# The reciprocal of an MLP's activation in a PSUM bank of its own, with three banks instead of four for the first sums

### What does this kernel compute?

```python
def _moe_ref(x, w_in, w_out):                 # first layer
    h = x @ w_in
    sp = np.where(h > 20.0, h, np.log1p(np.exp(np.minimum(h, 20.0))))
    g = h * np.tanh(sp)
    return (g @ w_out).astype(np.float32)

def _moe2_ref(x, w_in, w_out, a, b):          # second layer
    h = x @ w_in
    h2 = h * h
    h3 = h2 * h
    P = a[0] + a[1] * h + a[2] * h2 + a[3] * h3
    Q = 1.0 + np.abs(b[0]) * np.abs(h) + np.abs(b[1]) * h2
    g = P / (Q + 1e-06)
    return (g @ w_out).astype(np.float32)
```

### Which lines change?

The reciprocal is written to a PSUM bank instead of back to `t_d`, and the product reads it there. That bank is bank 2 through the first layer and the second layer's first chunk; the hidden sums have banks 7, 0 and 1 until then, in the order `HID`. From the second layer's second chunk on the hidden sums have the four banks 7, 0, 1 and 2, and the reciprocal is in bank 6, which the second layer's outputs don't use. The waits follow: hidden sums wait for the tile that had the bank last, which is three tiles back as a rule, and two for tile 15 and for tile 1 of a later chunk.

```diff
@@ -48,6 +48,7 @@
 W_FROM = 2
 LAG = 4
 READ_AT = 2
+HID = (0, 1, 2) * 4 + (0, 1, 2, 1)
 WRES = 6
 OT = HALF // P
 AWAY = 3
@@ -132,8 +133,19 @@
         g_lo = sb("g_lo", [P, 4, HALF], F32R, mlp)
         w_b = sb("w_b", [P, FT - WRES, 4, 512], F32R, mlp)
         bank = [ps(f"bank{i}", [512], mlp) for i in range(8)]
-        hid = [bank[i] for i in (7, 0, 1, 2)]
         acc = bank[3:7]
+
+        def narrow(layer, c):
+
+            return layer == 0 or opening(c)
+
+        def hid(layer, c, f):
+
+            return bank[(7, 0, 1)[HID[f]] if narrow(layer, c) else (7, 0, 1, 2)[f % 4]]
+
+        def inverse(layer, c):
+
+            return bank[2 if narrow(layer, c) else 6][:, 0:HALF]
 
         def w_tile(f, part):
             return w_a[:, f, part, :] if f < WRES else w_b[:, f - WRES, part, :]
@@ -292,6 +304,12 @@
                 return 0, w + 1
             return w % 2, (w - WRES) // 2 + 1 + (WRES if w % 2 == 0 else 0)
 
+        def hid_gap(layer, c, f):
+
+            if not narrow(layer, c):
+                return 2 if f == 1 else 4
+            return next(d for d in range(1, FT) if HID[f - d] == HID[f])
+
         def number(layer, c, f):
             return (layer * CH + c) * FT + f
 
@@ -507,9 +525,9 @@
             def hidden(layer, c, f):
 
                 n, w = number(layer, c, f), layer * FT + f
-                if layer == 0 and opening(c) and 0 < f < 4:
-
-                    pe.wait_ge(mx_ok, HEADS * QT - 1 + f // 3)
+                if layer == 0 and opening(c) and 0 < f < 3:
+
+                    pe.wait_ge(mx_ok, HEADS * QT - 1)
                 if layer == 0 and f == 0:
                     pe.wait_ge(xl_ok, XL + (PAIRS if opening(c) else 2 * PAIRS))
                     if opening(c):
@@ -519,11 +537,14 @@
                 pe.wait_ge(w_hi, 2 * w + 1)
                 pe.wait_ge(wi_lo, w + 1)
 
-                if layer == 1 and not (opening(c) and f < 4):
-                    pe.wait_ge(th_ok, n - TILES - 3)
-                elif layer == 1 or not (opening(c) and f < 4):
-                    pe.wait_ge(h_cp, n - 3)
-                z = hid[f % 4][:, 0:HALF]
+                gap = hid_gap(layer, c, f)
+                if layer == 1 and not opening(c) and f == 3:
+                    pe.wait_ge(g_ok, n - 3)
+                elif layer == 1 and not (opening(c) and f < gap):
+                    pe.wait_ge(th_ok, n - TILES - gap + 1)
+                elif layer == 1 or not (opening(c) and f < 3):
+                    pe.wait_ge(h_cp, n - gap + 1)
+                z = hid(layer, c, f)[:, 0:HALF]
                 for k in range(KT):
                     whi = w_tile(f, 0)[:, k * P:(k + 1) * P]
                     wlo = w_tile(f, 1)[:, k * P:(k + 1) * P]
@@ -658,7 +679,7 @@
                 act.wait_ge(min_ok, n + 1)
                 if not (opening(c) and f < 2):
                     act.wait_ge(hu_ok, n - 1)
-                fn(t_h[:, j, :], hid[f % 4][:, 0:HALF], ACT.Copy).then_inc(h_cp, 1)
+                fn(t_h[:, j, :], hid(0, c, f)[:, 0:HALF], ACT.Copy).then_inc(h_cp, 1)
 
             def first_front(c, f):
                 n, j = number(0, c, f), f % 2
@@ -682,7 +703,7 @@
 
             def second_layer(c, f):
                 n, j = number(0, c, f), f % 2
-                x = hid[f % 4][:, 0:HALF]
+                x = hid(1, c, f)[:, 0:HALF]
                 act.wait_ge(g1_ok, TILES + n + 1)
                 act.wait_ge(g_ok, TILES + n - 1)
                 fn(t_u[:, j, :], x, ACT.Square).then_inc(sq_ok, 1)
@@ -867,7 +888,7 @@
                 dve.wait_ge(g1_ok, n + 1)
                 if not (opening(c) and f < 2):
                     dve.wait_ge(u_ok, n - 1)
-                nc.vector.tensor_scalar(t_e[:, j, :], hid[f % 4][:, 0:HALF], 20.0, None, ALU.min).then_inc(min_ok, 1)
+                nc.vector.tensor_scalar(t_e[:, j, :], hid(0, c, f)[:, 0:HALF], 20.0, None, ALU.min).then_inc(min_ok, 1)
 
             def first_layer(c, f):
                 n, j = number(0, c, f), f % 2
@@ -876,20 +897,28 @@
                 elif not isinstance(c, int) or c < CH - 1:
                     clamp(c + 1, 0)
                 dve.wait_ge(d_ok, n + 1)
-                nc.vector.reciprocal(t_d[:, j, :], t_d[:, j, :]).then_inc(rc_ok, 1)
+                if opening(c) and f == 0:
+                    dve.wait_ge(mx_ok, HEADS * QT)
+                    dve.wait_ge(ex_ok, HEADS * QT)
+                else:
+                    dve.wait_ge(g_ok, n)
+                nc.vector.reciprocal(inverse(0, c), t_d[:, j, :]).then_inc(rc_ok, 1)
                 dve.wait_ge(rc_ok, n + 1)
                 dve.wait_ge(hu_ok, n + 1)
-                tt(t_g[:, j, :], t_g[:, j, :], t_d[:, j, :], ALU.mult).then_inc(g_ok, 1)
+                tt(t_g[:, j, :], t_g[:, j, :], inverse(0, c), ALU.mult).then_inc(g_ok, 1)
 
             def second_layer(c, f):
                 n, j = number(0, c, f), f % 2
                 dve.wait_ge(poly_ok, 4 * n + 4)
-                tt(t_g[:, j, :], hid[f % 4][:, 0:HALF], t_g[:, j, :], ALU.mult).then_inc(th_ok, 1)
+                tt(t_g[:, j, :], hid(1, c, f)[:, 0:HALF], t_g[:, j, :], ALU.mult).then_inc(th_ok, 1)
                 dve.wait_ge(dd_ok, n + 1)
-                nc.vector.reciprocal(t_d[:, j, :], t_d[:, j, :]).then_inc(rc_ok, 1)
+                dve.wait_ge(g_ok, TILES + n)
+                if not opening(c) and f == 0:
+                    dve.wait_ge(y_rd, KT * CH)
+                nc.vector.reciprocal(inverse(1, c), t_d[:, j, :]).then_inc(rc_ok, 1)
                 dve.wait_ge(rc_ok, TILES + n + 1)
                 dve.wait_ge(pp_ok, n + 1)
-                tt(t_g[:, j, :], t_g[:, j, :], t_d[:, j, :], ALU.mult).then_inc(g_ok, 1)
+                tt(t_g[:, j, :], t_g[:, j, :], inverse(1, c), ALU.mult).then_inc(g_ok, 1)
 
             def step(layer, c, f, w):
                 (first_layer, second_layer)[layer](c, f)
```

### Where does the old version spend its time?

The page is one execution under the profiler, slowest core; times in us unless marked ns, Lnnn a source line. Parts: engine busy times, 40 slices in busy tenths (PEclk is TensorE's granted clock), DMA queues, the critical chain, the costliest instruction groups (busy, mean ns, idle before and its releaser), DMA issues.

```text
span 826.7 us, 14973 instructions
## 1 busy us (share of the span) xinstructions
PE 776.2 (94%) x4368; PEld 726.1 (88%) x4368; DVE 743.5 (90%) x863; ACT 615.3 (74%) x1249; POOL 618.8 (75%) x576
## 2 busy tenths in 40 slices
PE   1799999999999889999999999999899999999997
PEld 1799888988988888999999999987788999999995
DVE  2688998989986999999889889999999999998996
ACT  1588888888886776867576666788778778777774
POOL 3446776676653899999879879989987777776775
PEclk8799999999999999999999999999999999999999
DMA  7456647547340133000000002322201001001001
GB/s 190 110 126 154 162 93 176 145 110 180 80 113 1 39 114 103 1 1 1 2 0 0 0 1 64 90 64 65 77 1 39 1 1 38 0 0 38 0 0 39
DMA packets 35929, 50.00 MB, mean 60 GB/s; under 512 B 4144, under 2 KB 20656, under 8 KB 35888
## 3 DMA queue, kind: packets, MB, share of 16 engines
q1 hardware_dynamic: 35888, 49.50, 23.2%
HBM read 26.29 MB, written 3.15 MB: 36 GB/s over the span
## 4 chain that ended last, share of the span: by engine, by line
PE 35%; POOL 15%; DVE 12%; issue 3%; ACT 2%; POOLq 0%; DVEq 0%; ACTq 0%
DVE t_d L889 7%; PE bank L531 6%; PE bank L532 6%; PE bank L530 6%; POOL t_g L1017 4%; POOL t_u L1014 4%; POOL g_lo L1034 3%; PE bank L557 3%; PE bank L559 3%; PE bank L558 3%; PE bank L565 3%; PE bank L567 3%; PE bank L566 3%; POOL w_b L1051 2%; DVE t_g L892 2%
## 5 line engine op out<-in xcount | busy, mean ns | idle before, releaser
L1034 POOL TENSOR_TENSOR g_lo<-t_g,g_hi 128x384 fp32r<-128x384 f32 x128 | 132.3, 1033 | 71.7 <-ACT g_hi L702 71.7
L879 DVE RECIPROCAL t_d<-t_d 128x384 f32<-128x384 f32 x64 | 162.6, 2541 | 6.5 <-ACT t_d L681 6.4
L889 DVE RECIPROCAL t_d<-t_d 128x384 f32<-128x384 f32 x64 | 162.4, 2538 | 1.3 <-POOL t_d L1026 1.3
L782 DVE TENSOR_SCALAR_CACHE_REDUCE prob<-ps_s 128x768 f32<-128x768 f32 x96 | 91.5, 953 | 21.3 <-PE ps_s L430 19.8
L595 ACT ACTIVATE prob<-prob,nmax 128x768 f32<-128x768 f32 x96 | 90.2, 940 | 26.0 <-DVE prob L782 25.7
L532 PE MATMUL bank<-x_hi,w_b 128*128 (+1 forms) x320 | 107.9, 337 | 0.0
L702 ACT ACTIVATE g_hi<-t_g 128x384 fp32r<-128x384 f32 x128 | 66.8, 522 | 55.2 <-DVE t_g L892 52.9
L531 PE MATMUL bank<-x_lo,w_b 128*128 (+1 forms) x320 | 107.9, 337 | 0.0
L530 PE MATMUL bank<-x_hi,w_b 128*128 (+1 forms) x320 | 107.8, 337 | 0.0
L797 DVE TENSOR_TENSOR pt_lo<-ps_t,pt_hi 128x384 fp32r<-128x384 f32 x160 | 81.4, 550 | 11.8 <-ACT pt_hi L607 11.1
L1017 POOL TENSOR_TENSOR t_g<-t_h,t_u 128x384 f32<-128x384 f32 x64 | 84.1, 1315 | 9.2
(11 more groups left out here) (124 smaller groups left out, 2312.5 us busy)
## 6 DMA issues: line engine op xcount, KB each, us to landing
w_raw<-moe_w_in_dram SPq DMA_DIRECT2D x32, 256.0 KB, 2.7
w_raw<-moe_w_out_dram SPq DMA_DIRECT2D x32, 256.0 KB, 2.6
q_raw<-q_dram SPq DMA_DIRECT2D x8, 384.0 KB, 4.3
k_raw<-k_dram SPq DMA_DIRECT2D x8, 384.0 KB, 4.7
v_raw<-v_dram SPq DMA_DIRECT2D x8, 384.0 KB, 4.1
qb<-q_hi SPq DMA_DIRECT2D x16, 192.0 KB
qa<-q_hi SPq DMA_DIRECT2D x16, 192.0 KB
qb<-q_lo SPq DMA_DIRECT2D x16, 192.0 KB
```

What stands on the lines that cost most here:

```text
L782: nc.vector.tensor_scalar(prob[:, t % 3, :].rearrange("p (o k) -> p o k", o=2), ps_s[:, t % 2, :, 0:HALF], MASKED, FAR, ALU.min, ALU.min, ...
L879: nc.vector.reciprocal(t_d[:, j, :], t_d[:, j, :]).then_inc(rc_ok, 1)
L889: nc.vector.reciprocal(t_d[:, j, :], t_d[:, j, :]).then_inc(rc_ok, 1)
L1034: tt(g_lo[:, f % 4, :], t_g[:, f % 2, :], g_hi[:, f % 4, :].bitcast(F32), ALU.subtract).then_inc(gl_ok, 1)
```

### How long did it take before?

| what | before |
|---|---|
| time of the profiled execution | 828.5 us |
| its span | 826.7 us |
| TensorE matmul busy | 776.2 us (94%) |
| VectorE busy | 743.5 us (90%) |
| GpSimd busy | 618.8 us (75%) |
| ScalarE busy | 615.3 us (74%) |
| TensorE busy of 360 to 430 us, and of 430 to 515 us | 70.00 of 70.00, 85.00 of 85.00 us |
| TensorE busy of 515 to 590 us | 68.85 of 75.00 us |
| TensorE busy of 590 to 650 us | 58.69 of 60.00 us |
| TensorE busy of 650 to 710 us, and of 710 to 770 us | 60.00 of 60.00 us each |
| reciprocal, `t_d` from `t_d`, first and second layer | 2541 and 2538 ns each, 64 times each |
| product `t_g` by `t_d`, first layer, 430 to 515 us | 813 ns each, 20 times |
| the same, 285 to 335 us | 560 ns each, 11 times |
| the same, second layer, whole run | 1005 ns each, 64 times |
| TensorE's granted clock from 360 us on | 1.00 |

### Faster or slower?

The edit hardly moved the run time (-0.42%).

| | before | after |
|---|---|---|
| median of 5 runs each | 828.07 us | 824.68 us |
| range | 827.9 to 828.39 | 823.48 to 826.64 |
| profiled execution, its span | 828.5, 826.7 us | 826.64, 824.8 us |
| VectorE busy | 743.5 us (90%) | 698.4 us (85%) |
| GpSimd busy | 618.8 us (75%) | 598.9 us (73%) |

The ratio of after to before is 0.9958, with a 95% interval of 0.9942 to 0.9974: the change makes the kernel 0.4% faster. The profiled execution of after is the slowest of its five, so its trace shows 1.9 us of the 3.4.

What follows compares the result with a forecast made beforehand. TensorE was taken as the limit in most of both layers, VectorE only where it also splits weights. 828.07 + 1.6 lost by the second layer's second chunk - 0.5 at the end gave about 829.0 us, range 824.0 to 832.5.

Steps and rivals of the forecast that it cites:

- TensorE is the limit outside of two stretches: Most of both layers: TensorE full from 330 to 515 us and from 610 us on, so a shorter VectorE step gives nothing.
- The product with a PSUM operand takes 0.547 us instead of 0.885: VectorE's product: 4 us gained over 12 second-layer tiles from 550 us on, 2.7 us over the last 11 first-layer tiles.
- In the opening chunk nothing is gained: First layer's opening chunk: no gain from the PSUM operand, as the product takes 0.56 us there already.
- Tile 15's hidden sums cost 2.4 us at the end of the opening chunk: Tile 15 waits for tile 13's bank; outputs begin near 332.0 us instead of 329.62, where TensorE is full.
- The transition loses 1.6 us in all by the second layer's second chunk: After 2.4 us of delay and 6.7 us of gain, next outputs at 609.7 us, against about 608.1 before.
- The last products give back 0.5 us: End of the kernel: the last products give back about 0.5 us.
- The other way: VectorE two tiles ahead at second layer's tile 15: 2.4 us paid, 6.7 us kept; faster by over 0.2% had 0.32.

### Why was the prediction wrong?

The main cause of the measured outcome: the reciprocal in PSUM makes the kernel 14 us faster, and what it is paid with, the fourth bank of the hidden sums, takes back 10 to 11 us. With the reciprocal back in SBUF and all else as in the change the kernel took 839.01 us instead of 824.68. With the reciprocal in PSUM and the order of the three banks turned from chunk to chunk, so that tile 15 of the three critical chunks waits for the tile three back and not two, it took 816.35 us. With the turned banks and the reciprocal in SBUF it took 830.38 us, where the kernel before took 828.34 us beside it. So it is 14.0 us for the operand, 8.3 us for tile 15's bank and 2.0 us for three banks instead of four: 828.34 - 14.0 + 8.3 + 2.0 = 824.6 us.

The prediction had 829.0 us, slightly slower, with both the gain and the cost too small. The measured time is inside its range; the direction was missed. Its sum was 1.6 us lost by the second layer's second chunk, nothing in the full chunks and 0.5 us given back at the end. The profiled executions have 1.5 us lost, 0.5 us gained and 2.9 us given back. So the term that turned the sign is the last one, and the first came out nearly right only because a gain left out and a cost left out offset each other.

- *TensorE is the limit outside of two stretches, so nothing is gained there.* This held but for 0.5 us. From the second to the third chunk of the first layer it is 67.04 us before and after, though VectorE is busy for 83.8 instead of 87.4 us of the 100 us from 400 us on.
- *The product with a PSUM operand takes 0.547 us instead of 0.885.* Right: 0.555 us. But the gain was counted on the product alone. From 550 to 610 us the eight weight splits behind it went from 1.573 to 0.996 us each, another 4.6 us of VectorE, which the sum left out.
- *In the opening chunk nothing is gained, since the product takes 0.56 us there already.* This step failed. The price of an instruction was taken for its own duration alone. By the timelines, the product held up GpSimd's product (1.34 us before, 1.02 after), and that held up VectorE's weight split: 1.51 us before, 1.18 us after. The step from one reciprocal to the next went from 4.95 to 4.62 us on average, 3.2 us over ten steps. That the operand and not the bank order does this is shown by both runs with the reciprocal in SBUF, where the split stays 1.50 us and GpSimd's product 1.34 us.
- *Tile 15's hidden sums cost 2.4 us at the end of the opening chunk.* The wait itself was forecast at 2.9 us and came at 2.62 us, but a term was missing: in the profiled execution the clock was at 1.2 GHz behind it, and the hidden sums took 3.67 us instead of 2.1. As VectorE was about 3 us early there, the next chunk starts 0.9 us late and not 2.4.
- *The transition loses 1.6 us in all by the second layer's second chunk.* It did, by 1.5 us, but by other numbers. The product of tile 13 ended at 606.61 us, 1.0 us earlier than the 607.6 us forecast, and the hidden sums behind it took 3.64 us instead of 2.1, again at the low clock; the outputs behind them began at 610.39 us and not 609.7, and before the change at 608.81 us and not 608.1. That the two differences agree is luck. In the first layer's last chunk there was a third wait of tile 15, of 1.97 us, which the prediction did not count. It made TensorE 3.9 us late at the second layer's start, but VectorE was 2.2 us early there, and VectorE's product of tile 13 set when tile 15 could begin.
- *The last products give back 0.5 us.* This is the term that was mis-sized: 2.9 us. Half a microsecond is what one product gets shorter. In both kernels ScalarE's copies of the outputs put VectorE behind at the start of the last chunk (10.8 us from tile 2's first hidden matmul to its reciprocal). Before, at 4.02 us per tile against TensorE's 4.16 us, it is still 8.4 us behind at the last tile; with its product 0.5 us shorter it is down to 5.6 us by tile 10. TensorE's last two waits for `g_lo` (1.33 and 1.18 us) are gone.
- *The other way: VectorE is so far ahead that the second layer's tile 15 does not wait, which ends near 824 us.* The measured 824.68 us is close to this by luck. TensorE did wait there, for 4.31 us.

The rows give 1.5 us late, 0.5 us gained and 2.9 us at the end: -1.9 us, the difference of the two spans. The median moved by 3.4 us, as the profiled execution of the change is its slowest, at 826.64 us; the other four took 823.48 to 824.69 us. Their traces were not kept, so the remaining difference is not explained. The mean granted clock alone does not order them: it was 0.986 in the profiled execution and 0.985 in the one of 824.68 us. How much each stretch at the low clock costs was not measured alone.

### What carries over to other kernels?

Where VectorE and GpSimd both work on SBUF, price a two-operand instruction by what it holds up on the other engine as well, and look at the neighbours' durations, not only at its own: a PSUM operand for one product was worth 14 us here, and with it went 45 us of VectorE's and 20 us of GpSimd's busy time.

When a rotation loses a buffer and the number of steps is no multiple of its length, one step reuses a buffer early. Put that step where the consumer is ahead, not at the end of a stretch in which it is the bottleneck: turning the order from chunk to chunk was worth 8.3 us.

A rough term for the end of a kernel should ask how far each engine is behind when the last tile comes: here it was sized at 0.5 us and measured 2.9 us.

### What did the runs show of the hardware?

After a wait of 2 to 4 us TensorE sometimes came back at 1.2 GHz and sometimes not. In the change's profile it did after waits of 2.62, 1.97 and 4.31 us (granted clock 0.71 to 0.73 over the 5 us around each); with the reciprocal in SBUF and the same waits it did not after 2.92 and 3.22 us, and after 4.04 us it fell from the seventh matmul on. Where it was low from the first matmuls, 12 hidden matmuls took 3.64 to 3.72 us instead of 2.1. So a wait of this length is worth up to 1.6 us more in one place than in another.

A mean granted clock has to be read with the matmuls' spacing. The profile of the turned banks with the PSUM operand shows 0.95 in every stretch from 280 us on, full ones too, and yet its chunk takes 67.04 us (397.19 to 464.23 us), as in the kernel before at 1.00.
